# Raw weights of layer 1 in four places and four DMAs a pair, with the first inputs split over two queues

**Profiler page.** The page is one execution under the profiler, slowest core; times in us unless marked ns, Lnnn a source line. Parts: engine busy times, 40 slices in busy tenths (PEclk is TensorE's granted clock), DMA queues, the critical chain, the costliest instruction groups (busy, mean ns, idle before and its releaser), DMA issues. The chain is left out here.

```text
span 2060.0 us, 27549 instructions
## 1 busy us (share of the span) xinstructions
PE 1993.8 (97%) x8688; PEld 1632.5 (79%) x8688; DVE 1733.3 (84%) x1761; ACT 1518.8 (74%) x1809; POOL 712.4 (35%) x444
## 2 busy tenths in 40 slices
PE   5789999999999999999999999999999999999998
PEld 4668778878887887887887888788788788788887
DVE  5436698988898989889888889898898988977987
ACT  6568667777777777876777777777787677777765
POOL 3246343242342433324325234243342432422410
PEclk9899999999999999999999999999999999999999
DMA  6358735434344444443444434444444443433453
GB/s 148 113 164 245 210 126 143 122 132 140 111 151 140 120 141 138 131 132 130 140 123 133 134 112 149 134 120 141 140 130 131 140 129 118 140 121 113 138 167 108
DMA packets 251519, 283.07 MB, mean 137 GB/s; under 512 B 179712, under 2 KB 187904, under 8 KB 251392
## 3 DMA queue, kind: packets, MB, share of 16 engines
q1 hardware_dynamic: 247040, 280.69, 45.0%
q10 hardware_dynamic: 4224, 1.05, 0.3%
q0 software_dynamic: 128, 0.00, 0.0%
HBM read 249.30 MB, written 32.37 MB: 137 GB/s over the span
## 5 line engine op out<-in xcount | busy, mean ns | idle before, releaser
L504 PE MATMUL acc<-hid_hi,wout 128*128 128x512 f32 (+1 forms) x3072 | 1146.9, 389 | 12.0 <-DVE hid_lo L1181 12.0
L504 PE MATMUL ring<-t_hi,s_w 128*128 128x512 f32 (+1 forms) x2720 | 1052.9, 394 | 49.1 <-DVE t_lo L1268 19.4
L504 PEld LDWEIGHTS acc<-hid_hi,wout 128*128 128x128 f32 x3072 | 577.0, 188 | 138.2 <-DVE hid_lo L1181 15.2
L504 PEld LDWEIGHTS ring<-t_hi,s_w 128*128 128x128 f32 x2720 | 516.7, 190 | 179.0 <-DVE xa L1218 26.5
L1461 POOL TENSOR_TENSOR xb<-xb,m_sb 128x512 f32<-128x512 f32 (+1 forms) x176 | 226.8, 1289 | 1178.3 <-ACT xb L924 1178.3
L504 PE MATMUL acc<-hid_lo,wout 128*128 128x512 f32 (+1 forms) x1536 | 595.3, 388 | 0.0
L504 PE MATMUL ring<-t_lo,s_w 128*128 128x512 f32 (+1 forms) x1360 | 532.4, 391 | 0.0
L1181 DVE TENSOR_TENSOR hid_lo<-xa,hid_hi 128x1024 fp32r<-128x1024 f32 (+1 forms) x192 | 382.3, 1991 | 42.4 <-ACT hid_hi L895 41.6
L504 PEld LDWEIGHTS acc<-hid_lo,wout 128*128 128x128 f32 x1536 | 288.5, 188 | 55.7
L916 ACT ACTIVATE m_sb<-ring 128x512 f32<-128x512 f32 (+1 forms) x176 | 104.7, 595 | 307.7 <-PE ring L504 303.8
L504 PEld LDWEIGHTS ring<-t_lo,s_w 128*128 128x128 f32 x1360 | 258.6, 190 | 49.1
(11 more groups left out here) (81 smaller groups left out, 1790.2 us busy)
## 6 DMA issues: line engine op xcount, KB each, us to landing
s_w<-s_kept SPq DMA_DIRECT2D x184, 512.0 KB, 3.7
s_w<-s_kept SPq DMA_DIRECT2D x176, 384.0 KB, 4.0
wout<-w_kept SPq DMA_DIRECT2D x96, 512.0 KB, 4.4
out_dram<-o_sb SPq DMA_DIRECT2D x88, 128.0 KB, 3.5
f_raw<-in_f_logit_dram SPq DMA_DIRECT2D x168, 64.0 KB, 3.5
x_raw<-in_x_dram SPq DMA_DIRECT2D x168, 64.0 KB, 2.8
s_kept<-ee SPq DMA_DIRECT2D x16, 512.0 KB, 3.1
s_kept<-s_w SPq DMA_DIRECT2D x8, 512.0 KB, 3.8
```

The source lines that it names most:

```text
L504: mm = nc.tensor.matmul(out_ap, lhs[a], rhs[b], start=start and t == 0, stop=stop and t == 2)
```

**Old kernel.**

| | us |
|---|---|
| median of 3 executions | 2062.95 |
| lowest | 2061.25 |
| span of the profiled execution (2062.02 us as timed) | 2060.0 |
| TensorE busy | 1993.8 (97%) |
| VectorE busy | 1733.3 (84%) |
| ScalarE busy | 1518.8 (74%) |
| GpSimd busy | 712.4 (35%) |

**Reference program.**

```python
sig = 1.0 / (1.0 + np.exp(-f_logit))
f = lower_bound + (1.0 - lower_bound) * sig
for t in range(S):                       # S = 6080 steps, 2 batches
    h = f[:, t] * h + (1.0 - f[:, t]) * x[:, t]
    y[:, t] = h
z = np.maximum(y @ w_in, 0.0) ** 2 @ w_out            # layer 1
h = z @ w_in2
out = np.where(h > 0.0, h, np.exp(np.minimum(h, 0.0)) - 1.0) @ w_out2   # layer 2
```

**Patch.**

- **Places.** Layer 1's raw quarters have four places: the two halves of `o_sb`, then `u_sb` and `z_raw[:, 0]`; pair p uses place p % 4 (`r_place`). Layer 2 keeps the two of `o_sb`. `r_loaded` has four semaphores.
- **DMAs.** A pair's raw quarters of layer 1 come in four DMAs, one per quarter, each of 128 partitions by 512 B, in place of eight of 32 partitions.
- **When.** SP issues the raw loads of pairs 0, 1 and 2 at the start, that of pair 3 once the first scan is done (`scanned0`, since `z_raw` holds the gates), and in pair p of block 0 that of pair p+4 (p below 4) or of layer 2's pair p-4 (p is 4 or 5).
- **First inputs.** f_logit of batch 1, then x of batch 1, are issued half on SP's queue and half on ScalarE's.
- **Sums.** GpSimd's first sums wait for all four of the first scan's low parts (`y0_lo`); ScalarE's copies of the first two pairs' sums stand later.
- **Loads before stores.** In pairs 6 and 7 of block 0 `load_q`, and of block 1 `load_sums` and `load_s`, stand ahead of the stores of that pair.
- **Guards.** `keep_z` and the first write of `u_sb` wait for the last readers of the new places.

```diff
+        def r_place(layer, p):
+            return p % 4 if layer == 1 else p % 2
+
+        def r_slot(layer, p):
+            v = r_place(layer, p)
+            if v < 2:
+                t = o_sb[:, v, :, :, :].rearrange("p k c e -> p (k c e)")
+            else:
+                t = (u_sb if v == 2 else z_raw[:, 0]).rearrange("p n s -> p (n s)")
+            return t.rearrange("p (x m) -> p x m", m=P)
...
             def load_raw_in(layer, p):
-                dst = r_slot(p)
-                v = PAIRS * (layer - 1) + p
-                if v >= 2:
-                    raw_in_done(1, v - 2)
-                    sp.wait_ge(sums_lo, v - 1)
+                dst = r_slot(layer, p)
+                loaded = r_loaded[r_place(layer, p)]
+
+                old = (1, p - 4) if layer == 1 else ((1, p + 4) if p < 2 else (2, p - 2))
+                if layer == 1 and p == 3:
+
+                    sp.wait_ge(scanned0, CH * B)
+                if old[1] >= 0:
+                    raw_in_done(*old)
+                    sp.wait_ge(sums_lo, PAIRS * (old[0] - 1) + old[1] + 1)
                 for c in range(CH):
-                    o = dst[:, 0:4:3, :] if c == 0 else dst[:, 1:3, :]
...
-                    for a in range(G):
-                        sp.dma_start(o[a * SQ:(a + 1) * SQ], win1_v[a, :, c, p]).then_inc(r_loaded[p % 2], DMA_INC)
+                    for f in range(2):
+                        sp.dma_start(dst[:, QI[f, c]], win1_v[:, :, c, p, f]).then_inc(loaded, DMA_INC)
...
+                        if p >= PAIRS - 2:
+                            load_q(nxt)
                         keep_sums(1, p)
-                        if p < PAIRS - 2:
-                            load_raw_in(1, p + 2)
-                        else:
-                            load_raw_in(2, p + 2 - PAIRS)
-                            load_q(nxt)
+                        if p < 4:
+                            load_raw_in(1, p + 4)
+                        elif p < 6:
+                            load_raw_in(2, p - 4)
...
+                        else:
+                            load_sums(nxt)
+                            load_s(nxt)
                         keep_q(2, p)
                         keep_sums(2, p)
                         keep_w2(p)
...
+            load_raw_in(1, 2)
             load_raw_out(1, 0)
             load_f(1, 0)
             load_x(1, 0)
+            load_raw_in(1, 3)
             keep_q(1, 0)
...
                 if known(ph.i, 0):
+
                     act.wait_ge(scanned0, CH * B)
+                    act.wait_ge(raw_lo, PAIRS - 2)
+                    act.wait_ge(sums_lo, PAIRS)
...
+                if v == 0:
+
+                    pool.wait_ge(y0_lo, CH * B)
```

More of the change, by code:

```diff
@@ L218, in gated_scan_two_ffn @@
         consts_done = sem("consts_done")
-        r_loaded = [sem(f"r_loaded{v}") for v in range(2)]
+        r_loaded = [sem(f"r_loaded{v}") for v in range(4)]
         wr_loaded = sem("wr_loaded")
@@ L285, in _, with load_rows @@
             out_v = out.rearrange("(b t) d -> b t d", b=B)
-            def load_rows(src, b, t0, n, dst, loaded):
-                for a in range(G):
+            def load_rows(src, b, t0, n, dst, loaded, parts=range(G)):
+                for a in parts:
                     rows = src[b, bass.ds(t0, n), a * ROWRUN:(a + 1) * ROWRUN]
@@ L471, in phase @@
                         load_w2(pair_of(ph, p))
-            load_rows(f_logit, 1, 0, S, xa[:, 1].rearrange("p n s -> p (n s)"), f0_loaded[1])
+            load_rows(f_logit, 1, 0, S, xa[:, 1].rearrange("p n s -> p (n s)"), f0_loaded[1], range(2))
+            load_rows(x, 1, 0, S, xb[:, 1].rearrange("p n s -> p (n s)"), x0_loaded[1], range(2))
             load_raw_in(1, 0)
@@ L750, in quarters_hi @@
             def quarters_hi(layer, p):
-                act.wait_ge(r_loaded[p % 2], r_count(layer, p))
+                act.wait_ge(r_loaded[r_place(layer, p)], r_count(layer, p))
                 if layer == 1:
@@ L760, in quarters_hi @@
                     o, n = q2_new(p), 3
-                nc.scalar.activation(o[:, 0:n, 0, :], r_slot(p)[:, 0:n], ACT.Copy).then_inc(raw_hi, 1)
+                nc.scalar.activation(o[:, 0:n, 0, :], r_slot(layer, p)[:, 0:n], ACT.Copy).then_inc(raw_hi, 1)
             def sums_hi_of(layer, p):
@@ L949, in phase, with load0 @@
                         step(ph, p)
-            def load0(src, b, dst, loaded):
-                for a in range(G):
+            def load0(src, b, dst, loaded, parts=range(G)):
+                for a in parts:
                     rows = src[b, 0:S, a * ROWRUN:(a + 1) * ROWRUN]
@@ L971, in split0 @@
                 nc.scalar.activation(t_hi[0][:, BI[c, b], :], y_raw[:, c, b, :], ACT.Copy).then_inc(y0_hi, 1)
-            load0(x, 1, xb[:, 1], x0_loaded[1])
+            load0(f_logit, 1, xa[:, 1], f0_loaded[1], range(2, G))
+            load0(x, 1, xb[:, 1], x0_loaded[1], range(2, G))
             load0(f_logit, 0, xa[:, 0], f0_loaded[0])
@@ L1199, in step @@
                 dve.wait_ge(m1_kept, s + 1)
-                if not early(s):
+                if early(s):
+                    dve.wait_ge(raw_lo, PAIRS - 3)
+                    dve.wait_ge(sums_lo, PAIRS - 1)
+                else:
                     dve.wait_ge(u4_done, s)
@@ L1345, in sums_lo_of @@
                 t = sums_new(p)
[L1346 removed]
+                nc.gpsimd.tensor_tensor(t[:, :, 1, :].bitcast(F32R), r_slot(layer, p)[:, NQ:NQ + NS], t[:, :, 0, :],
                                         ALU.subtract).then_inc(sums_lo, 1)
```

29 lines of the change are left out of this document (11 added, 18 removed).

**Estimate beforehand.** TensorE, busy 97%, bounds the kernel, so only waits and lower clock in the first 235 us can be won. Pair 17 at 204.8 instead of 234.7 saves 29.9 us: 2062.0 - 29.9 = 2032 us, range 2022 to 2045.

**Effect.** The kernel now needs 1.3% less time.

The changed kernel takes 2035.09 us (median of 4 executions, 2033.7 to 2035.23) against 2062.48 for the kernel before: a ratio of 0.9868, with a 95% interval of 0.9848 to 0.9887. The prediction said 2032 us, range 2022 to 2045, within 2% of before. The profiled execution has a span of 2032.8 us.

What follows compares the result with a forecast made beforehand.

Steps and rivals of the forecast that it cites:

- The bound and the cycle: Block 0: raw loads come some two pairs early, the quarters' store path stays below 10.9 us, so TensorE sets the pace.
- The loads: Layer 1's raw loads: four DMA engines, at most 30 ns a row, 3.8 us a pair; these carry 9.4 of 10.9 us.
- third rival: Pairs in block 0: the quarters' store still holds each, 0.5 us for 5 pairs, start later; about 2041 us, chance 0.16.
- Start: Up to the first matmul after the scan's last results: pair 1's quarters at 21.2 us, plus 8.5, gives 29.7, 1.4 later.
- First pairs: Pairs 2 and 3: pair 3's quarters' copy waits for the store until 47.2 us; pair 4 begins at 61.9, not 63.2.
- Pairs 4 to 15: Twelve pairs at 10.9 us are 130.8, plus 0.3 for the second block's first input; pair 16 at 193.0.
- Layer 2's first pair: Pair 16: load within 0.5 us of need, 10.2 of matmuls, 1.1 wait for m1's copy; pair 17 at 204.8.
- Sixteen engines: Raw loads spread over sixteen DMA engines, pair 4 at 57.1 us: 2027 us, chance 0.22.
- No wait at all after the last input: TensorE never waits after 26.7 us, pair 17 at 194.4, 40.3 us sooner: 2022 us, chance 0.05.
- No effect: Block 0's period stays near 16.8 us; only the last boundary's 4 to 5 us come: 2057 us, chance 0.04.
- The slower one: Raw rows on four engines cost far more than 30 ns; 2% slower at 109 ns, 2115 us at 120; chance 0.04.
- The quarters' store that holds each pair: Block 0: near-full engines, raw rows growing to 45 ns, so the store still holds pairs; about 2041 us, chance 0.16.

Runs made afterwards that it cites:

- e11_two_runs: Changed kernel with each of a pair's four raw loads cut into two of 64 partitions, source walked as two runs: 2044.22 us, ratio 0.9910.
- e1_wide: Changed kernel with layer 1's raw quarters again in eight DMAs a pair of 32 partitions, in the four places: 2030.73 us, ratio 0.9842.
- e5_inputs_whole: Changed kernel with f_logit and x of batch 1 whole on one queue each, as before: 2034.58 us, ratio 0.9857.
- e8_all: Changed kernel with eight wide raw loads a pair, pair 1's store and w_out load first, and layer 2's first operands loaded earlier: 2023.76 us, ratio 0.9807.
- e2_narrow_two_places: Kernel before with only its raw loads changed to the four new DMAs a pair: 2070.21 us, ratio 1.0032.
- e9_narrow_all: Changed kernel, its four narrow raw loads kept, with pair 1's store and w_out load first and layer 2's first operands loaded earlier: 2025.40 us, ratio 0.9817.
- e7_pair1_first: Changed kernel with pair 1's quarters' store and w_out load issued ahead of the first store of sums: 2027.30 us, ratio 0.9826.
- e3_sums_early: Changed kernel without the hold of the first sums, ScalarE's two copies of sums one step earlier: 2028.40 us, ratio 0.9829.

**Why the prediction was right, point by point.**

**The bound and the cycle.** Right. The load of raw quarters is nowhere waited for after the start, pairs 4 to 15 take 10.89 us each (10.9 predicted), and the quarters' store holds ScalarE 1.9 us in three waits, none longer than 0.8. From pair 4 on there is one of them, of 0.83, and TensorE does not feel it. But the margin was thinner than I had worked out. The path from the issue of the store of sums to the landing of the quarters' store, which I had put at 6.7 us, and 1.7 more with the slower load, took 10.4 (58.53 to 68.90) and 9.3 (68.69 to 78.03) in the two pairs that have a narrow load in it.

**The loads.** Right: four engines, 27 ns a row against the bound of 30. "In a steady pair these engines then carry ... 9.4 of 10.9 us" was right as a sum and wrong as a picture. Layer 1's last raw load is issued at 69.14 us, in pair 4, so hardly more than one of pairs 4 to 7 carries narrow rows, and the third rival's 0.5 us for 5 pairs had no place to occur. The sentence on the Trainium skill ("DMA: Bandwidth & Descriptors", "Why a DMA increments its semaphore by 16 and not by 1") can be closed: its rule gives four engines for this load and two for that of e11_two_runs, and 26.7% and 14.6% of 16 engines agree.

**Start.** The end was close, 30.19 against 29.7 us, and that was luck: two wrong steps made it so. Pair 1's quarters were copied at 18.96, not 21.2, and from there to the last input it took 11.2 us, not 8.5. The step that failed is the choice of path: I led it from pair 1's quarters, and after their copy ScalarE idled for TensorE instead. In before, after, e1_wide, e5_inputs_whole and e8_all the last input follows the first matmul by 13.1, 13.8, 13.4, 13.8 and 13.4 us: what is late is the first scan. I had looked at the narrow loads' cost for the quarters only, and not for the f_logit of batch 0 beside them, on ScalarE's queue, which came 1.8 us too late for VectorE. In e11_two_runs pair 1's quarters are waited for by TensorE, through GpSimd's low parts, 1.0 us, in e2_narrow_two_places 0.3, in the changed kernel not at all.

**First pairs.** Pair 2 at 35.78 (35.9), the sums' store at 38.38 (38.8), pair 3's quarters at 47.64 (47.2), its second product at 54.06 (53.6), pair 4 at 62.30 (61.9). The times are right; the reason is only half right, since 4.48 of the 5.19 us of waiting ended with the w_out rows and not with the quarters' store. Both are late for one cause, the queue behind the store of sums, so the sum did not suffer. The "1.0, and some 0.7" that the hold should win are 0.5 as measured at the last input (0.3 and 0.7 in the two comparisons, counted from the first matmul).

**Pairs 4 to 15.** 130.7 us for 130.8. The 0.3 that I had added for the second block's input do not show; pair 8 starts 43.5 us after pair 4.

**Layer 2's first pair.** This is the term that was mis-sized. I let the load land within 0.5 us of need. It landed 2.2 late, having taken 6.2 us from issue. In return the 1.1 us for ScalarE's copy of m1 did not appear: it ran at 200.36, and TensorE was late itself. Of the lower clock I had counted nothing here: 45 matmuls took 11.9 us again, 1.7 more than 10.2. So 0.5 + 10.2 + 1.1 = 11.8 was 2.2 + 11.9 = 14.1: 2.3 of the 3 us by which the forecast missed. In all, 27.6 us came up to pair 17 in place of 29.9; the rest is in the stretch behind it (1825.6 against 1825.3) and in the difference between profiled span and timed execution.

**The other rivals.** Sixteen engines: excluded by the 26.7%. No wait at all after the last input, 2022: e8_all, with three more edits, shows that this state exists, at 2023.76, and e9_narrow_all, with two, at 2025.40. No effect: excluded. The slower one needs 109 ns a row; it was 27. The quarters' store that holds each pair: not in the changed kernel, but it came with two engines, in e11_two_runs.

**What to carry to other kernels.**

When a queue is in order, a wait added for one DMA is paid by what stands behind it: ask what that is before the wait is judged, since the same wait cost 6.7 us here with one order of the queue and nothing with another (2023.76 with it, 2024.64 without). A deeper prefetch can carry the gain of a change while another of its parts costs something that the depth hides; run such a part alone on the kernel before, and take it out of the one after. And when fewer, larger DMAs are put in place of many, look at how the outer walk of their source divides, not only at their number.

**What the runs showed of the hardware.**

- Partitions did not decide a load's speed here; the outer walk did. 128 partitions with a source of four runs moved at 80 GB/s on a quarter of the engines, 64 partitions with two runs at 43 GB/s, and 32 partitions with 32 runs had up to eight tenths of the engines busy.
- A narrow load delays wide DMAs that stand behind it. In e1_wide the w_out loads issued from 50 to 80 us landed 3.0 to 3.8 us after their issue, the two that stand behind a narrow load in the changed kernel 6.0 and 5.3 us. Quarters' stores took 3.9 to 4.6 against 6.8 and 5.4 us.
- Short waits of TensorE cost more than their length where its granted clock falls from 2.4 to 1.2 GHz after them, and their length does not decide that here. At pair 16 waits of 2.19 us (the changed kernel) and 2.0 us (e5_inputs_whole) were followed by 3.4 us at half clock, those of 1.9 us (e1_wide), 1.8 us (e7_pair1_first) and 1.5 us (e3_sums_early) by none. At the last input it was the other way round: a wait of 1.77 us in e8_all was followed by 3.4 us at half clock, one of 2.09 us in the changed kernel by none. What decides it stays open.
